# Scores for the row maxima of the last 64 queries: full-height tiles of the split operands in place of unsplit quarter-array products

### What does this kernel compute?

```python
def _attn_ref(q, k, v, M_prev, z_prev, beta):            # B, H, S, D = 4, 8, 576, 64
    scores = scale * np.matmul(q, k.transpose(0, 1, 3, 2))
    scores = np.where(causal, -1000000000.0, scores)
    scores = scores - scores.max(-1, keepdims=True)       # the row maxima
    a = np.exp(scores)
    a /= a.sum(-1, keepdims=True) + 1e-09
    local = np.matmul(a, v)
    ...                                                   # memory read-out, gate
    return (g * mem_out + (1 - g) * local).astype(np.float32)

def reference(...):
    x = _attn_ref(...)          # to 2304 rows of 512
    x = _moe_ref(x, ...)        # 8 experts, top 1
    return _moe2_ref(x, ...)    # 512 -> 2048 -> 512
```

### What was edited?

The tail's scores for the row maxima are now made from the high parts, on a tile of the last 128 queries (448 to 575), of which the upper 64 rows are the tail. The 576 keys are too many for what is left of two banks, so 256 keys (320 to 575, with the mask) join step 1 and 320 keys (0 to 319, no mask) are step 3. Each part has a reduction of its own, and a small instruction takes the smaller of the two negated maxima. The tail's negated maxima lie for both heads on partitions 64 to 127 now, a column for each head, so the matmuls that subtract them (four in unit 2 and one in unit_tail, for each head) take all 128 rows with the last 64 columns of the identity, where they took 64 rows each.

```diff
--- before.py
+++ after.py
@@ -116,6 +116,7 @@
             wg = sb(p1, "wg", [P, DC, E])
             gbuf = sb(p1, "gbuf", [P, 4, H])
             negmax = sb(p1, "negmax", [P, 2, QT, 2], BF16)
+            tail_most = sb(p1, "tail_most", [P, 2, 2])
             rinv = sb(p1, "rinv", [P, 2, QT])
             minv = sb(p1, "minv", [P, 2, 2, QT])
             logit = sb(p1, "logit", [P, QT, E])
@@ -217,6 +218,9 @@
         LG, PFX, TOT = (B_OUT + 1, FREE), (B_OUT + 1, FREE), (B_OUT + 1, FREE + QT * E)
         COPIES = (BANK - FREE - QT * E + E) // E
 
+        ROW_TILES = (((0, 0, P), (2 * P, 0, 3 * P)), ((P, 0, 2 * P), (S - P, MAIN // 2 + TAIL, S)),
+                     ((3 * P, 0, 4 * P),), ((S - P, 0, MAIN // 2 + TAIL),))
+
         A_B, TURN_B, Y_B = 4, (5, 6), 2
         H_B, T_B = (3, 6), (4, 5, 7)
 
@@ -469,32 +473,19 @@
             def mask_keys(out, at, stop):
                 return nc.tensor.matmul(out, negtri[at, at], identb[at, at], start=False, stop=stop)
 
-            def row_scores(b, m, tiles):
+            def row_scores(b, m, step):
 
                 r, at = m % 2, 0
-                for i in tiles:
-                    keys = P * (i + 1)
+                for first, low, high in ROW_TILES[step]:
+                    keys = high - low
                     for h in range(2):
-                        nc.tensor.matmul(ps[:, B_MAX + h, at:at + keys], qhi[half(h), r, P * i:P * i + P],
-                                         khi[half(h), r, 0:keys], start=True, stop=False)
-                    for h in range(2):
-                        mm = nc.tensor.matmul(ps[:, B_MAX + h, at + P * i:at + keys], identb[:], negtri[:],
-                                              start=False, stop=True)
+                        mm = nc.tensor.matmul(ps[:, B_MAX + h, at:at + keys], qhi[half(h), r, first:first + P],
+                                              khi[half(h), r, low:high], start=True, stop=high < first + P)
+                    if high == first + P:
+                        for h in range(2):
+                            mm = nc.tensor.matmul(ps[:, B_MAX + h, at + keys - P:at + keys], identb[:], negtri[:],
+                                                  start=False, stop=True)
                     at += keys
-                mm.then_inc(s_done, 1)
-
-            def row_scores_tail(b, m):
-
-                r = m % 2
-                for h in range(2):
-                    nc.tensor.matmul(ps[half(h), B_MAX, :], qraw[half(h), r, MAIN:S], kraw[half(h), r, 0:MAIN],
-                                     start=True, stop=True)
-                for h in range(2):
-                    nc.tensor.matmul(ps[half(h), B_MAX + 1, 0:TAIL], qraw[half(h), r, MAIN:S],
-                                     kraw[half(h), r, MAIN:S], start=True, stop=False)
-                for h in range(2):
-                    mm = nc.tensor.matmul(ps[half(h), B_MAX + 1, 0:TAIL], identb[half(h), half(h)],
-                                          negtri[half(h), half(h)], start=False, stop=True)
                 mm.then_inc(s_done, 1)
 
             def maxima(b, m, step):
@@ -507,10 +498,7 @@
                         pe.wait_ge(memx_done, pair)
                 else:
                     pe.wait_ge(max_done, pair * STEPS + step)
-                if step < STEPS - 1:
-                    row_scores(b, m, ((0, 2), (1,), (3,))[step])
-                else:
-                    row_scores_tail(b, m)
+                row_scores(b, m, step)
 
             def block(out, m, j, first, last, stop=True):
 
@@ -524,8 +512,8 @@
                         mask_keys(out(h)[:, 0:P], slice(0, P), False)
                 if first == MAIN:
                     for h in range(2):
-                        mm = nc.tensor.matmul(out(h)[:, 0:TAIL], negmax[half(h), r, QT - 1, 0:1].to_broadcast([HD, P]),
-                                              identb[half(h), half(h)], start=False, stop=True)
+                        mm = nc.tensor.matmul(out(h)[:, 0:TAIL], negmax[:, r, QT - 1, h:h + 1].to_broadcast([P, P]),
+                                              identb[:, P - TAIL:P], start=False, stop=True)
                     return mm
                 for i in range(first // P, last // P):
                     for h in range(2):
@@ -573,8 +561,8 @@
                     mask_keys(ps[half(h), B_OUT, FREE:FREE + TAIL], half(h), False)
                 for h in range(2):
                     mm = nc.tensor.matmul(ps[half(h), B_OUT, FREE:FREE + TAIL],
-                                          negmax[half(h), r, QT - 1, 0:1].to_broadcast([HD, HD]),
-                                          identb[half(h), half(h)], start=False, stop=True)
+                                          negmax[:, r, QT - 1, h:h + 1].to_broadcast([P, HD]),
+                                          identb[:, P - TAIL:P], start=False, stop=True)
                 mm.then_inc(u_done, 1)
 
             def memory(b, m):
@@ -1144,15 +1132,17 @@
 
                 dve.wait_ge(s_done, (b * PB + m) * STEPS + step + 1)
                 most = negmax[:, m % 2, :, :]
+                at = 0
+                for first, low, high in ROW_TILES[step]:
+                    scores_of = ps[:, B_MAX:B_MAX + 2, at:at + high - low]
+                    if first == S - P:
+                        ins = nc.vector.tensor_reduce(tail_most[:, step // 2, :], scores_of, AX_X, ALU.max, negate=True)
+                    else:
+                        ins = nc.vector.tensor_reduce(most[:, first // P, :], scores_of, AX_X, ALU.max, negate=True)
+                    at += high - low
                 if step == STEPS - 1:
-                    ins = nc.vector.tensor_reduce(most[:, QT - 1, 0:1], ps[:, B_MAX:B_MAX + 2, :]
-                                                  .rearrange("p a b -> p (a b)")[:, 0:S], AX_X, ALU.max, negate=True)
-                else:
-                    at = 0
-                    for i in ((0, 2), (1,), (3,))[step]:
-                        ins = nc.vector.tensor_reduce(most[:, i, :], ps[:, B_MAX:B_MAX + 2, at:at + P * (i + 1)], AX_X,
-                                                      ALU.max, negate=True)
-                        at += P * (i + 1)
+                    link(ins)
+                    ins = nc.vector.tensor_tensor(most[:, QT - 1, :], tail_most[:, 0, :], tail_most[:, 1, :], ALU.min)
                 ins.then_inc(max_done, 1)
 
             def memory_part(b, m, prev):
```

### Where does the old version spend its time?

The page is one execution under the profiler, slowest core; times in us unless marked ns, Lnnn a source line. Parts: engine busy times, 40 slices in busy tenths (PEclk is TensorE's granted clock), DMA queues, the critical chain, the costliest instruction groups (busy, mean ns, idle before and its releaser), DMA issues.

```text
span 1116.4 us, 19807 instructions
## 1 busy us (share of the span) xinstructions
PE 1060.7 (95%) x7011; PEld 899.2 (81%) x7012; DVE 509.6 (46%) x968; ACT 334.1 (30%) x533; POOL 201.8 (18%) x134
## 2 busy tenths in 40 slices
PE   7999999999998799899999977999999999999998
PEld 4788888888786587788778765999988999899997
DVE  5555564664614634622552464343433434334332
ACT  3223234233210524411521353222223223232222
POOL 0001232141221422600440265010100101000000
PEclk9999999999969899999999998999999999999999
DMA  3123143151134833811551353110100101000000
GB/s 90 52 50 131 34 103 121 45 177 36 25 121 135 319 122 105 266 42 38 167 209 38 112 188 124 29 29 29 29 1 28 28 28 28 1 27 1 29 1 29
DMA packets 57675, 88.46 MB, mean 79 GB/s; under 512 B 30608, under 2 KB 30608, under 8 KB 57616
## 3 DMA queue, kind: packets, MB, share of 16 engines
q1 hardware_dynamic: 47808, 65.35, 18.8%
q10 hardware_dynamic: 6768, 12.32, 3.3%
q0 software_dynamic: 3040, 9.96, 2.8%
HBM read 67.68 MB, written 19.94 MB: 78 GB/s over the span
## 4 chain that ended last, share of the span: by engine, by line
PE 67%; issue 20%; POOL 6%; DVE 2%; DMA 2%; ACT 1%; ACTq 1%; SPq 1%; DVEq 0%; POOLq 0%
PE ps L837 18%; PE ps L850 18%; PE ps L612 9%; POOL wparts L402 6%; PE ps L520 6%; PE ps L789 2%; PE ps L587 2%; PE ps L478 2%; PE ps L635 2%; PE ps L533 2%; PE ps L490 1%; PE ps L470 1%; PE ps L481 1%; DVE negmax L1153 1%; PE ps L822 1%
## 5 line engine op out<-in xcount | busy, mean ns | idle before, releaser
L837 PE MATMUL ps<-th,wparts 128*128 128x384 f32 x768 | 198.3, 339 | 4.5 <-ACT orow L1072 3.0
L850 PE MATMUL ps<-wparts,gh 128*128 128x512 f32 x576 | 179.4, 392 | 0.0
L837 PEld LDWEIGHTS ps<-th,wparts 128*128 128x128 f32 x768 | 142.1, 190 | 12.8 <-issue 3.9
L766 PE MATMUL ps<-wparts,xh 128*128 x368 | 119.9, 408 | 14.5 <-DVE xl L1331 11.8
L837 PE MATMUL ps<-tl,wparts 128*128 128x384 f32 x384 | 130.2, 339 | 0.0
L850 PEld LDWEIGHTS ps<-wparts,gh 128*128 128x128 f32 x576 | 106.6, 188 | 18.3
L789 PE MATMUL ps<-wparts,hh 128*128 x352 | 112.1, 400 | 7.7 <-POOL wparts L402 5.6
L850 PE MATMUL ps<-wparts,gl 128*128 128x512 f32 x288 | 113.7, 395 | 0.0
L1417 DVE TENSOR_SCALAR act_g<-act_g 128x384 f32<-128x384 f32 x96 | 34.5, 360 | 168.6 <-ACT act_g L1061 168.6
L612 PE MATMUL ps<-vbuf,probT 128*128 128x65 f32 (+1 forms) x896 | 110.7, 272 | 0.0
L402 POOL TENSOR_TENSOR wparts<-stage,wparts 128x1024 fp32r<-128x1024 f32 x32 | 89.3, 2804 | 108.9 <-ACT wparts L900 108.8
(11 more groups left out here) (189 smaller groups left out, 1532.7 us busy)
## 6 DMA issues: line engine op xcount, KB each, us to landing
stage<-weights SPq DMA_DIRECT2D x52, 512.0 KB, 4.7
stage_first<-weights SPq DMA_DIRECT2D x28, 512.0 KB, 4.8
xs<-x_sorted ACTq DMA_DIRECT2D x24, 256.0 KB, 2.7
y_slots<-yrow ACTq DMA_DIRECT2D x23, 256.0 KB, 2.1
kraw<-kT SPq DMA_DIRECT2D x16, 288.0 KB, 3.5
qraw<-qT SPq DMA_DIRECT2D x16, 288.0 KB, 4.3
out<-orow SPq DMA_DIRECT2D x18, 256.0 KB, 2.1
vbuf<-v_main SPq DMA_DIRECT2D x32, 128.0 KB, 2.4
```

What stands on the lines that cost most here:

```text
L766: mm = nc.tensor.matmul(ps[:, half, :], x[:, c, :], wparts[:, at], start=c == 0 and x is xh and part == 0, stop=c == DC - 1 and x is xl)
L837: mm = nc.tensor.matmul(ps[:, H_B[f % 2], 0:GN], wparts[:, at:at + P], x[:, r, c, :], start=c == 0 and x is th and part == 0, stop=c == DC ...
L850: mm = nc.tensor.matmul(ps[:, j, :], x[:, f % RING, P * j:P * j + P], wparts[:, at:at + D], start=f == 0 and x is gh and part == 0, stop=f ...
```

### How long did it take before?

| What | Value |
|---|---|
| Time, median of 3 runs | 1118.12 us (1117.98 to 1118.86) |
| Profiled execution: its own time, its span | 1118.12 us, 1116.4 us |
| Busy, whole span: TensorE, VectorE, ScalarE, GpSimd | 1060.7, 509.6, 334.1, 201.8 us |
| Busy from 60 to 300 us: TensorE, VectorE | 237.27, 136.52 us of 240 |
| Granted TensorE clock from 60 to 300 us, share of full speed | 1.00 |
| TensorE waiting for row maxima from 25 to 330 us | 1.6 us in 4 waits at line 490 |
| VectorE row reduction of 512, 576, 768, 1024 elements, mean | 690, 760, 948, 1223 ns |
| Records of the tail's scores (lines 490, 493, 496), busy | 17.2, 4.5, 3.1 us |
| Records of the tail's maxima subtracted (lines 527, 575), busy | 13.5, 3.2 us |

### Did it help?

The kernel now needs 8.6% more time.

| | Before | After |
|---|---|---|
| Median | 1117.33 us (1113.27 to 1168.0, 12 runs) | 1219.07 us (1205.64 to 1249.16, 12 runs) |
| Ratio, after to before | | 1.086, 95% interval 1.0823 to 1.0896 |
| Profiled execution, span | 1116.4 us | 1207.1 us |
| Busy: TensorE, VectorE | 1060.7, 509.6 us | 1154.2, 525.7 us |

A forecast was written before the change was run, and what follows sets the result against it. TensorE was taken to set the pace. Per pair, -0.28 us from the scores, 0.76 us for four blocks and 0.10 us for the tail block gave +0.58 us, 9 us in all: 1127.0 us, range 1116.5 to 1133.0.

The forecast's parts named there:

- TensorE sets the pace, and VectorE has room: From 60 to 300 us: TensorE busy 237 of 240 us, VectorE little over half, with room for about 1 us more a pair.
- The unsplit score step for the tail: In each pair, the tail's unsplit 1.16 us gives way to one product pair of 320 keys, 0.35 us: a gain of 0.81.
- The score step that takes in the tail's other 256 keys (step 1): In each pair, a product pair of 256 keys with its masks is added, costing 0.53 us.
- A full-height subtraction between half-height products: In four blocks a pair: 0.09 us emptying the halves, 0.05 on the way back, 0.05 for lost overlap; 0.19 us each.
- The sum of +0.58 us a pair: TensorE's net added time a pair, from scores, four blocks and the tail block; 9 us in all.
- So what counts is TensorE's time for each of the 16 pairs: Where the change acts, TensorE's time for each pair was taken to decide the result; net +0.58 us a pair.
- the case to the other side: Full-height subtractions follow without emptying, about 0.05 us each; -0.03 to -0.3 us a pair, ending at 1114 us; chance of faster 0.13.

### Why was the prediction wrong?

The main cause: the change lets TensorE's granted clock fall from full (1.00, the level of 2.4 GHz) to half (0.50, 1.2 GHz) for about half of the attention part. Its mean from 28 to 402.77 us is 0.76, which with two levels means 48% of the stretch, 180 us, at half. A row of 24 probability-value products that takes 2.58 us at full clock (389.07 to 391.65) takes 4.65 us there (82.47 to 87.12), so these 180 us would have been about 100 at full clock, an estimate from the two durations: about 80 us lost. It agrees with what is left of the 90.8 us by which the attention part grew, once the direct cost of 12.6 us (0.79 us a pair at full clock) is taken off.

What brings the clock down is the subtraction of the tail's maxima, which the change turned from half-height matmuls (64 rows for each head) into full-height ones, set between half-height products of 64 columns: two of them behind every six products in each of the four tail blocks, which are a pair's scores for its last 64 queries. With this alone put into the kernel before, the time was 1229.57 us (ratio 1.0946); with this alone taken back in the changed kernel it was 1123.94 us (1.0023); with the same eight matmuls put ahead of the 24 products, and not between them, 1122.21 us (1.0038). In the trace of the changed kernel the clock falls 11 times in the first 15 pairs, each time within 1.3 us of the end of a pair's four tail blocks; three pairs that came to these blocks at full clock kept it.

Point by point:

- TensorE sets the pace, and VectorE has room: right. VectorE got 0.91 us a pair more (681, 825 and 161 ns for the two reductions and the minimum, less 760 ns), and TensorE's waits for row maxima were 0.9 us in the whole attention part.
- The unsplit score step for the tail, 1.16 us, becomes one of 0.35: right, 0.34 measured. The score step that takes in the tail's other 256 keys (step 1) grows by 0.53 us: right. With the subtraction put back to half height, these two give a pair of 17.44 us in place of 17.71.
- A full-height subtraction between half-height products costs 0.19 us a block: nearly right, 0.24 (0.62 us a block, 0.38 before). The subtraction starts 0.21 us behind the start of the last product, not 0.12, and the next product 0.16 us behind the subtraction, not 0.04. The Trainium skill, TensorEngine Tiling (Array Packing), Tiling Modes, says that a change of tiling mode drains TensorE; the trace agrees, by 0.09 us on the way to full height and 0.12 us on the way back.
- The sum of +0.58 us a pair, 9 us in all: 0.79 us measured in a pair at full clock, 12.6 us in 16. For this part direction and mechanism were right.
- The step that failed: "So what counts is TensorE's time for each of the 16 pairs", summed from durations at full clock alone. The clock's 1.00 in the table was taken as given, while the change stretched each tail block from 0.38 to 0.62 us with the same products in it. The clock was no term of the sum, nor of the case to the other side, in which the subtractions cost little and the time ends at 1114 us. About 78 of the 91 us by which the span grew are this missing term; the direct cost was 3 to 4 us more than the forecast 9.
- The new way of making the scores may cost a little clock of its own: with the subtraction back at half height, the expected 4 us of gain were not measured, and the clock fell in some stretches (0.89 from 28 to 60 us). That the removed unsplit products are the reason is not shown: with the eight subtractions moved ahead these products are missing too, and the clock was 1.00 from 28 to 300 us.

The Trainium skill, TensorE: Matmul & The Clock Gate, Part 1, says that half rate is the default and that activity of the array releases it. The two levels agree with the traces (0.50 and 1.00 by the microsecond), and so does the sign of the run with added work: with about 12 us of useless products in the broken-up blocks the changed kernel took 1149.58 us and not 1219.07, and of its first 15 pairs the three without such products all lost the clock, of the twelve with them one.

### What carries over to other kernels?

A granted clock of 1.00 is a state that the order of the matmuls upholds, not a constant: ahead of a change that makes a busy stretch of TensorE thinner, look for the thinnest stretches of the loop (here 64-column products with a matmul of another height behind every six) and price the case that the clock halves there. Keep matmuls of one height together, and put a lone one of another height where a neighbour has its height already; here the order alone was worth 8%. It is not every change of height that costs the clock: the kernel before has full-height masks and subtractions behind the half-height products of its larger blocks, and its clock is 1.00 from 60 to 300 us. To tell a direct cost from a lost clock, compare a pair at full clock in both traces first.

### What was not expected of the hardware?

TensorE's busy share by the records stays at 1.00 in each microsecond while the clock falls (74 to 78 us), so that share does not show what the clock goes by. Once down, it stayed at 0.50 for 40 us (84 to 124 us) through more than one whole pair of heads; this was in the longest such stretch, and others lasted 7 us (159.0 to 165.8) to 20 us (230.7 to 251.2). And one change of order, with the same matmuls, moved the mean clock from 60 to 300 us from 0.76 to 1.00.
